# Whole refills, sums head by head in 64 columns, counts with all columns and known tiles in a linear-attention scan with two mixtures of experts

## What was changed

1. `refill` issues one whole load of `rk` (128 partitions) instead of two of 48; `prep_ks` waits for 16 instead of 32 per load.
2. `summed` makes one product for each head, 64 columns loaded (48 and 16 of zeros) and 48 streamed, two heads of a pair in the two halves of the partitions. `st_sum` has half the columns; VectorE adds in two operations of 64 partitions; GpSimd reads `st_sum` twice through a broadcast.
3. At the start of the scan the second chunk's `prep_ks`, `prep_rs` stand ahead of the first masked scores, and the copies into `w_end` behind them; GpSimd waits for them inside the loop.
4. `counts` and `narrowed` load all 128 columns or rows whatever the step's width; `at_least`, `okays`, `passed` are cleared once, in the first mixture.
5. Search 0: the 20 known tiles' largest key, preferred expert and key halves are worked out before the last logits come; these go to another bank (1), and `new_keys` works on the last four tiles alone. The first count is cut at tiles 8, 18 and 24 (`CUTS`). The logit sums of f = 6 and 7 both stand behind `low_part` 6.
6. `spots` counts its two parts apart (`r_oh`), so that `numbers` can begin with the first (`cut`).
7. TensorE's order: `products(0, 18, 30)` ahead of `numbers(1)`; one part of `products(0)` moved behind `narrowed(2, 5)`; the pass of `around` for s = 2 is taken out of the loop (`late`): four parts between `ties(2)` and `ranks(2)`, numbers after part 19, and two parts for each count. VectorE's pass for s = 2 likewise puts `low_part` 0 to 2 ahead.
8. At the end, the last third of the rows (b = 2) takes the part of f = 5 late, behind the other two thirds' last parts.

```diff
             def refill(n, c):
                 eng.wait_ge(a_rs, g + 1)
-                for lo, _ in HEADS:
-                    eng.dma_start(rk[lo:lo + D, c % SLOTS, :, :], rk_t[g + SLOTS, lo:lo + D, :, :]).then_inc(a_rk[c % SLOTS], 16)
+                load(rk, rk_t, g + SLOTS, c % SLOTS, a_rk)
...
@@ VectorE, start of the scan
             turned_powers()
-            decays()
+            decay()
+            prep_ks(0, 1)
+            prep_rs(0, 1)
             sum_own(0, 1)
             masked_scores(0, 0)
-            prep_ks(0, 1)
-            prep_rs(0, 1)
+            decays()
...
-                            eng.tensor_tensor(st_sum[:], st[:], added, ALU.add).then_inc(a_sm, 1)
+                            for lo, i in HEADS:
+                                sums = eng.tensor_tensor(st_sum[lo:lo + 64], st[lo:lo + 64, :, i * D:(i + 1) * D], added[lo:lo + 64], ALU.add)
+                            sums.then_inc(a_sm, 1)
...
@@ VectorE, end of the first mixture and search 0
+            def known_keys():
+                step(eng.tensor_scalar(keys[:, KNOWN, :], keys[:, KNOWN, :], 0.0, None, ALU.add))
+                highest(KNOWN)
...
+            prefer(KNOWN)
+            split_keys(raw, KNOWN)
+            find(0, 0)
...
+                for first, end in zip(cuts, cuts[1:]):
+                    eng.tensor_tensor(at_least[:, first:end, 0:k], ...).then_inc(r_ge, 1)
+                    if isinstance(s, int) and s == 0 and t == 0 and end == CUTS[0][-2]:
+                        new_keys()
...
+            def new_keys():
+                eng.wait_ge(l_lg, 1)
+                step(eng.tensor_scalar(keys[:, NEW, :], ps[:, 1, 0:TPB * E2]..., 0.0, None, ALU.add))
+                highest(NEW)
+                prefer(NEW)
+                split_keys(raw, NEW)
...
@@ TensorE
                 for a in range(PAIRS):
-                    k = eng.matmul(ps[:, 6, a * 2 * D:(a + 1) * 2 * D], kp[:, par, a].rearrange("p i d -> p (i d)"),
-                                   rkv[:, slot, 2, 2 * a * D:2 * (a + 1) * D], start=True, stop=True)
+                    for lo, i in HEADS:
+                        k = eng.matmul(ps[lo:lo + 64, 6, a * D:(a + 1) * D], kp[:, par, a, i, :],
+                                       rkv[:, slot, 2, (2 * a + i) * D:(2 * a + i + 1) * D], start=True, stop=True)
...
-                    m = eng.matmul(ps[0:k, 3, 0:E2], at_least[:, j, 0:k], pref[:, j, :], start=(j == 0), stop=(j == TILES - 1))
+                    m = eng.matmul(ps[:, 3, 0:E2], at_least[:, j, :], pref[:, j, :], start=(j == 0), stop=(j == TILES - 1))
...
-            products(0, 18, 28)
-            numbers(1)
-            products(0, 28, 30)
+            products(0, 18, 30)
+            numbers(1, JH)
...
             ties(2)
-            ranks(2)
-            with eng.Fori(2, E2 - 2) as s:
+            around(2, late=True)
+            with eng.Fori(3, E2 - 2) as s:
                 around(s)
```

More of the change, by code:

```diff
@@ L461, in _ @@
             prep_own(0, 2)
-            eng.wait_ge(a_set, 3)
             def sequence(n, last=False):
@@ L769, in _, with find @@
             last_expert(NTB - 1, True)
[L770 to L786, removed]
+            def find(s, t):
+                k = WIDTHS[t]
+                key, skip = (upper_key, key2)[t >= 3], k % 2
+                cands = first_c[:, t // 3, 1:1 + k] if t % 3 == 0 else narrow[:, skip:skip + k]
+                if t > 0:
+                    eng.wait_ge(r_c, s * STEPS + t)
+                if t == 3:
+                    step(eng.scalar_tensor_tensor(out=key2[:], in0=upper_key[:], scalar=narrow[:, 0:1], in1=lower_key, op0=ALU.subtract, op1=ALU.add))
+                cuts = CUTS[0 if isinstance(s, int) and s == 0 else 1]
+                for first, end in zip(cuts, cuts[1:]):
+                    eng.tensor_tensor(at_least[:, first:end, 0:k], key[:, first:end].unsqueeze(2).to_broadcast([P, end - first, k]),
+                                      cands.unsqueeze(1).to_broadcast([P, end - first, k]), ALU.is_ge).then_inc(r_ge, 1)
+                    if isinstance(s, int) and s == 0 and t == 0 and end == CUTS[0][-2]:
+                        new_keys()
+            def new_keys():
+                eng.wait_ge(l_lg, 1)
+                step(eng.tensor_scalar(keys[:, NEW, :], ps[:, 1, 0:TPB * E2].rearrange("p (j e) -> p j e", e=E2), 0.0, None, ALU.add))
+                highest(NEW)
[4 more added lines that the diff above has]
+            find(0, 0)
             def low_part(s, f):
@@ L836, in number @@
                     eng.tensor_reduce(idx[:, s, :], ps[:, 3, 64:64 + 2 * QB].rearrange("p (a z) -> p a z", z=2), AX.X, ALU.add).then_inc(r_idx, 1)
-            def find(s, t):
-                k = WIDTHS[t]
-                key, skip = (upper_key, key2)[t >= 3], k % 2
-                cands = first_c[:, t // 3, 1:1 + k] if t % 3 == 0 else narrow[:, skip:skip + k]
-                if t > 0:
-                    eng.wait_ge(r_c, s * STEPS + t)
-                if t == 3:
-                    step(eng.scalar_tensor_tensor(out=key2[:], in0=upper_key[:], scalar=narrow[:, 0:1], in1=lower_key, op0=ALU.subtract, op1=ALU.add))
-                for half in range(2):
-                    here = slice(half * JH, (half + 1) * JH)
-                    eng.tensor_tensor(at_least[:, here, 0:k], key[:, here].unsqueeze(2).to_broadcast([P, JH, k]),
-                                      cands.unsqueeze(1).to_broadcast([P, JH, k]), ALU.is_ge).then_inc(r_ge, 1)
             def judge(s, t):
@@ L923, in around @@
                 close(s + 1, lambda: low_part(s - 1, 6))
-            step(eng.tensor_scalar(keys[:], keys[:], 0.0, None, ALU.add))
-            prefer()
-            split_keys(raw)
-            for t in range(STEPS):
+            judge(0, 0)
+            eng.tensor_copy(jp, jp_b)
+            for t in range(1, STEPS):
                 find(0, t)
                 judge(0, t)
-                if t == 0:
-                    eng.tensor_copy(jp, jp_b)
             eng.wait_ge(x2_out, 16 * NTB)
```

166 lines of the change are left out of this document (105 added, 61 removed).

## What the kernel has to compute

```python
# 1. linear attention with decay, state 48x48 for each batch and head
for t in range(S):
    y[:, :, t] = r_t @ (state + (u * k_t) ⊗ v_t)
    state = w * state + k_t ⊗ v_t
# 2. mixture of 4 experts, each over all tokens, weighted by p
for e in range(4):
    out += p[:, e] * (relu(x @ w1[e]) @ w2[e])
# 3. mixture of 8 experts, capacity 384: pairs (token, expert) in the
#    order of the logits; a token goes to the first expert with room
logits = x @ w_gate
for idx in np.argsort(-logits.flatten()):
    if not assigned[tok] and counts[e] < 384:
        assigned[tok] = e; counts[e] += 1
for e in range(8):
    out[mask_e] = relu(x[mask_e] @ w1[e]) @ w2[e]
```

## The kernel as it stood

| | |
|---|---|
| runs | 1251.51, 1253.67, 1257.47 us; median 1253.67 |
| profiled execution | 1252.23 us, span of its records 1250.0 us |
| busy, share of the span | PE 95%, PEld 86%, DVE 43%, POOL 30%, ACT 25% |
| instructions | 22527, of them 8458 matmuls |
| read from HBM, written | 68.56 MB, 9.44 MB |

### Its profile

One profiled execution on the slowest core, in us unless ns is written; L12 is line 12 of the kernel. 1 busy time (PEld: TensorE's weight loads), 2 busy tenths in 40 slices (PEclk: granted clock), 3 DMA queues, 4 the chain that ended last, 5 costly groups with the idle time before them and its releaser, 6 DMA issues.

```text
span 1250.0 us, 22527 instructions
## 1 busy us (share of the span) xinstructions
PE 1188.4 (95%) x8458; PEld 1074.5 (86%) x8458; DVE 539.1 (43%) x1361; ACT 307.3 (25%) x667; POOL 372.8 (30%) x302
## 2 busy tenths in 40 slices
PE   5888999999999999999999999999974989999997
PEld 5777999999999999999999999999973878888997
DVE  8887312222222222222212226676756666665411
ACT  5775111111111111111111111111111233333552
POOL 6878200004400001700000520000003456666884
PEclk9988999999999999999999999999985989999999
DMA  8994200001200000300000010000003333333531
GB/s 259 269 258 125 82 0 0 0 0 38 63 1 0 0 0 0 101 0 0 0 0 0 0 51 25 25 25 25 26 26 120 121 102 108 120 125 102 172 106 38
DMA packets 27687, 78.53 MB, mean 63 GB/s; under 512 B 4000, under 2 KB 7456, under 8 KB 27520
## 3 DMA queue, kind: packets, MB, share of 16 engines
q1 hardware_dynamic: 24576, 68.57, 18.4%
q0 software_dynamic: 3072, 9.44, 2.3%
HBM read 68.56 MB, written 9.44 MB: 62 GB/s over the span
## 4 chain that ended last, share of the span: by engine, by line
PE 85%; DVE 6%; POOL 4%; issue 2%; DMA 2%; ACT 0%; SPq 0%; DVEq 0%; POOLq 0%; ACTq 0%
PE ps L1085 26%; PE ps L1087 25%; PE ps L1086 25%; PE ps L1182 3%; DMA rkv<-rkv_tok 2%; POOL w_lo L509 1%; PE ps L1035 1%; PE ps L1046 1%; PE ps L1196 1%; DVE at_least L849 1%; PE ps L1230 1%; PE ps L1062 1%; DVE onehot L827 1%; POOL ruk L440 0%; POOL out L498 0%
## 5 line engine op out<-in xcount | busy, mean ns | idle before, releaser
L1085 PE MATMUL ps<-w_hi,h_hi 128*128 128x384 f32 x960 | 327.9, 342 | 0.0
L1087 PE MATMUL ps<-w_hi,h_lo 128*128 128x384 f32 x960 | 322.9, 336 | 0.0
L1086 PE MATMUL ps<-w_lo,h_hi 128*128 128x384 f32 x960 | 322.0, 335 | 0.0
L711 DVE SCALAR_TENSOR_TENSOR h_lo<-ps,h_hi 128x512 fp32r<-128x512 f32 x192 | 132.9, 693 | 423.9 <-ACT h_hi L373 423.9
L1085 PE MATMUL ps<-xs,w_hi 128*128 (+2 forms) x768 | 295.4, 385 | 0.9 <-POOL w_lo L434 0.4
L1087 PE MATMUL ps<-xs,w_lo 128*128 (+2 forms) x768 | 293.3, 382 | 0.0
L1086 PE MATMUL ps<-xs,w_hi 128*128 (+2 forms) x768 | 292.9, 381 | 0.0
L373 ACT ACTIVATE h_hi<-ps 128x512 fp32r<-128x512 f32 x192 | 115.1, 600 | 676.0 <-PE ps L1087 676.0
L432 POOL TENSOR_TENSOR w_hi<-w_raw,zero_t 128x768 fp32r<-128x768 f32 x26 | 38.2, 1468 | 513.0 <-PE ps L1087 513.0
L1085 PEld LDWEIGHTS ps<-w_hi,h_hi 128*128 128x128 f32 x960 | 180.3, 188 | 7.0
L1086 PEld LDWEIGHTS ps<-w_lo,h_hi 128*128 128x128 f32 x960 | 180.3, 188 | 6.2
(11 more groups left out here) (155 smaller groups left out, 1002.9 us busy)
## 6 DMA issues: line engine op xcount, KB each, us to landing
w_raw<-experts SPq DMA_DIRECT2D x96, 384.0 KB, 3.4
rkv<-rkv_tok SPq DMA_DIRECT2D x24, 576.0 KB, 6.4
rk<-rk_t SPq DMA_DIRECT2D x42, 192.0 KB, 5.2
x_rows<-x_tok SPq DMA_DIRECT2D x6, 768.0 KB, 3.5
rk<-rk_t SPq DMA_DIRECT2D x3, 512.0 KB, 7.2
wg_b<-w_gate_rows SPq DMA_DIRECT2D x1, 1536.0 KB, 6.3
xg<-x_rows,idx POOLq DMA_INDIRECT x24, 3.3
out<-yo,idx POOLq DMA_INDIRECT x24, 2.6
```

The source lines that it names most:

```text
L711: eng.scalar_tensor_tensor(out=h_lo[:, f % SLOTS, :], in0=ps[:, 4 + f % SLOTS, :], scalar=0.0, in1=h_hi[:, f % SLOTS, :].bitcast(fp32), op ...
L1085: eng.matmul(out, a_hi, b_hi_, start=first, stop=False)
L1086: eng.matmul(out, a_hi, b_lo_, start=False, stop=False)
L1087: return eng.matmul(out, a_lo, b_hi_, start=False, stop=last)
```

## Expected

Bound: VectorE early in the scan, late refill loads after, then serial search and TensorE waits. Terms 3.0 + 11.5 + 3.4 + 2.2 + 2.8 + 3.4 + 0.5 = 26.8 off 1252.2 gave 1225 us, range 1214 to 1241.

## Measured

New time over old: 0.9695, so faster.

The changed kernel takes 1218.64 us (median of four runs, 1216.57 to 1224.32) where the kernel before takes 1254.45: ratio 0.9695, 95% interval 0.9651 to 0.9739. The profiled execution took 1218.38, its span 1216.2: 33.8 us less than the span before, where 26.8 were forecast.

A forecast was written before the change was run, and what follows sets the result against it.

The forecast's parts named there:

- The refills: Late attention scan: whole rk loads bring fifteen chunks from 4.60 us to VectorE's 3.83, a gain of 11.5 us.
- the signs named: Observations listed beforehand as showing the forecast right, such as chunk pace, DMA share, count times and the list 2 wait.
- The rival on bytes: Scan refills: the late rate is the memory's, so whole loads lose 10.7 us; total 1248 us, chance 0.05.
- The sums in 64 columns: Scan: sixteen 64-column products for eight of 96, and VectorE's add in two; no change, add up to 0.2 us × 16.
- a rival: Half of it: refills give half of 11.5 us, late pass and search reorder nothing; 1237 us, chance 0.14.
- The start of the scan: First chunks: moving the second chunk's scaling ahead removes VectorE waiting between 16.07 and 22.91 us, a gain of 3.0 us.
- Counts with all columns: Searches: 24 counts at 128 columns take 0.60 us, gaining 0.9 us a search; 3.4 us for searches 3 to 6.
- Search 0: Second mixture's first search: known tiles worked out before the last logits gain 2.1 plus 1.25 us, together 3.4 us.
- Search 1 and the numbers of list 1: Products ahead of list 1's numbers save 0.9 of a 1.30 us wait; with search 1's counts 2.2 us.
- List 2 and the late pass: Products moved into list 2's waits gain 1.4 us, plus 0.9 for counts and 0.5 for the clock: 2.8 us.
- The tail: End of the kernel: block 0 finishes one product part sooner, so all three scatters start sooner, 0.5 us.

The follow-up runs named there:

- e1: Kernel before with whole 512 KB refills of rk and nothing else: 1245.19 us, ratio 0.9934.
- e2: Changed kernel with the two 192 KB half refills of rk again: 1228.49 us, ratio 0.9808.
- e10: Changed kernel with the copies into w_end and the masked scores ahead of the second chunk's scaling again: 1222.72 us, ratio 0.9717.
- e9: The changed kernel itself run once more, unaltered: 1219.82 us, ratio 0.9706.
- e6: Kernel before with 128 columns loaded in counts and all 128 rows in the narrowing products: 1232.81 us, ratio 0.9813.
- e7: Changed kernel with the pass around list 2 back in the loop, as before: 1220.46 us, ratio 0.9717.
- e11: e4 with the first weight tile's high part made ahead of the last state but one, its low part behind it: 1214.16 us, ratio 0.9649.
- e4: Changed kernel with each 64-column product written to its own place, so VectorE adds once over 128 partitions: 1215.54 us, ratio 0.9731.
- e12: The kernel of e11 run once more: 1212.67 us, ratio 0.9663.

## Looking back

### Why the prediction was right, and where its steps were wrong

The refills, the largest term, gave their time by the mechanism that was forecast. Of the rest, terms that were too large and too small made up for each other, which is luck. Three of the signs named came true: 24 counts in 0.60 us at every width, the first count's end 3.37 us behind the last logits instead of 5.97, and 0.80 us at the ranks of list 2. The chunks of 3.8 to 3.9 us, the last key scaling at 97 us and the DMA engines under 90% did not (4.09 us, 102.26 us, and a share of 0.91 while loads run).

*The refills* were the right mechanism at nearly the right size: 10.3 us alone (e1), 11 when undone (e2), 11.5 forecast. The rival on bytes is out. The loads did not go as far out of the way as the 3.30 us a chunk said: up to 96 us the engines are still busy for 0.91 of the time.

*The sums in 64 columns* were costed at "zero, or up to 0.2 us × 16". This step failed: the two adds and what follows cost 0.41 us in each adding chunk, because the refills had made VectorE the bound. Undoing it brought 2.8 us, not 16 × 0.41 = 6.4, since `rkv` and GpSimd are then late. The forecast named both in a rival, GpSimd with "nearly as long for a chunk as VectorE" and a landing of rkv late "by some tenths", and did not put them into the sum.

*The start of the scan* was forecast at 3.0 us. e10 shows 1.1 (1.7 beside e9) at the fourth key scaling, and not whether it reaches the end. The step took all of the 6.84 us of the earlier trace rows above 3.83 for VectorE's order. In the trace VectorE waits 2.64 us there: 0.72 and 0.46 for TensorE, and the longest for ScalarE,

```profile
22.43 0.56 DVE L639 TENSOR_TENSOR xs<-ps,xs 128x384 f32 x1 [1.46 <-ACT xs L347]
```

Of these, e10 keeps the one for `xs` (1.27 us). With the halves (e2) the new order gains nothing, since `rkv` is late there.

*Counts with all columns:* forecast 0.9 us a search, measured 3.0 in a steady slot. The step looked at the 24 counts alone: 2 × 0.27 + 4 × 0.09 = 0.9. It left out the six products behind the counts (0.38 to 0.29), the six behind the narrowing (0.38 to 0.28) and the twelve narrowing products (together 1.2 to 0.3 in the chain, and the one behind them 0.12 to 0.04): 0.5 + 0.6 + 1.0 = 2.1 more. All three are in the chain that the earlier trace rows were taken from, between its rows. This is the largest mis-sized term: e6 shows 2.1, 5.9 and 9.1 us in the stretches to numbers 0, from 1 to 3 and from 3 to 6, where the forecast had 0.45, 1.8 and 2.5 for it, some 12 us less.

*Search 0:* 3.4 forecast, 5.6 measured: the known tiles gave 2.5 to 2.8 of the 2.9 put down for them, the wide loads 2.1 instead of 0.45, and the split of the one-hot rows, put at 0, 0.7.

*Search 1 and the numbers of list 1:* 2.2 forecast. Beside profiles with as long a low level, 37.41 before (20.2 us) and 35.31 in e9 (20.8), it is 2.1.

*List 2 and the late pass:* its own share was forecast at 1.4 without counts, plus 0.5 for the clock; e7 gives 1.3. The 8.0 us from numbers 1 to 3 are this, two searches' wide loads (some 6) and the chance of a low stretch.

*The tail* was 0.5 us, as forecast.

### What to carry to other kernels

When an edit takes a bound away, cost all edits beside it against the next bound, not against the old profile: the second add was hidden while the loads were late (e2) and not after. When loads are made quicker, read the chain around them and price the instruction behind each, not only the group itself. And queues with 3.84 and 3.97 us a chunk, with loads close behind them, are nearly one bound: removing one moves little.

### What the runs showed of the hardware that was not expected

Products whose loads leave out rows or columns of the array follow each other more slowly than products whose loads fill it with zeros (0.12 against 0.03 us in the narrowing, 0.87 against 0.60 for 24 counts), and the fp32 product behind them takes about 0.09 us more (0.38 against 0.29 and 0.28 us in the chains).

With loads into 128 partitions a packet takes less engine time than with loads into 48 (0.163 and 0.215 us over all packets of the stretch), so that padding with a third more bytes paid. The loads beside them gain as well: `rkv`'s packets of 4608 bytes, the same in all kernels, take a mean of 0.278 us in the kernel before and 0.271 in e2, but 0.193 in the changed kernel and 0.189 in e1. The Trainium skill (SBUF — State Buffer, section Door 1: The DMA port swizzle) says that the rate depends on how many ports the partitions reach, and that the lower 64 reach half of them; e1 and e2 agree, and no run here shows a port.

TensorE can pause in the midst of a row of products that wait for nothing the profile shows, late in the scan, in the outputs of the third chunk behind the loop; in e11 (timeline of TensorE):

```profile
97.37 0.37 PE L1101 MATMUL ps<-att,rkv 128*32 128x128 f32 x1 [2.59 <-issue]
```

The same place took 1.93 us in e4, 0.86 in e12 and 1.02 in e10. In e11 the low level follows it (96.7 to 103.5 us). An instruction packet of 16 KB was read at 95.2 us in e11, but also at 95.0 in e4 and 93.6 in e12. Whether that is the cause was not tested.
